# The last 1024 tokens of layer 1 as a seven-product scheme, and probabilities moved through DRAM

## The diff under test

Layer 1 keeps its plain form for the first three tiles. The last two tiles (1024 tokens) are done together in nine periods of seven products, each product six matmuls of 512 columns. All attention is placed beside the first three tiles; the attention output of the last two tiles is kept as plain float32 and split into seven high and low operands. The weights are loaded again, summed and split for each period, into three buffers. The probabilities of a pair are turned in one VectorE instruction of 1024 elements a partition, written to DRAM with one DMA and read back with four, to put the blocks on their partitions. The wait of `w_out`'s preparation and the conversion of the first tile for layer 2 move behind the new periods, the latter from GpSimd to VectorE.

```diff
 EARLY = 4
+PLAIN = 3
...
+COLS = 512
+LATE = N - 2 * COLS
+L1_PERIODS = 3 * C1 // 2
+L1_PRODUCTS = (0, 3, 2, 1, 4, 5, 6)
+PARTS_AT = (0, 1, 3, 2, 4, 5, 6)
+SUMS = (3, 2, 5, 4)
+W_BUFS = 3
+assert LATE == TOK * FIRST_PIECE[PLAIN] and L1_TILES - PLAIN == 2
...
+SPREAD = {1: (2.28, 0.58), 2: (2.50, 6.00)}
+LEAD = {1: 2, 2: 2, 3: 2, 4: 2}
 LAG = {1: (1.16, 0.84), 2: (0.27, 4.48), 3: (1.15, 1.32), 4: (6.41, 1.14)}
 AROUND = {
-    "SP": {"k": ("score", -5.0), "q": ("score", -5.05), "v": ("values", -5.0)},
...
-    "POOL": {"norm": ("score", 4.84)},
+    "DVE": {"max": ("score", 0.18), "invert": ("score", 1.30), "turned": ("values", -2.2), "x_lo": ("values", 1.36)},
+    "POOL": {"norm": ("score", 1.40)},
 }
 STEP_APART = 0.51
-TURN_APART = -0.37
-OF_PAIRS = ("k", "q", "score", "values", "x_hi", "x_lo")
...
+    "ACT": (("part_hi", 0, 7.5), ("part_hi", 1, 8.5), ("ws_hi", 0, 13.5), ("part_hi", 2, 13.8), ("part_hi", 3, 14.4),
+            ("part_hi", 4, 15.0), ("part_hi", 5, 15.6), ("part_hi", 6, 16.2)),
+    "DVE": (("ws_sum", 0, 12.8), ("part_sum", 0, 13.0), ("part_sum", 1, 13.2), ("part_sum", 2, 13.6), ("part_sum", 3, 14.0),
+            ("part_lo", 4, 15.6), ("part_lo", 5, 16.2), ("part_lo", 6, 16.8)),
+    "POOL": (("part_lo", 0, 8.5), ("part_lo", 1, 9.5), ("ws_lo", 0, 13.8), ("part_lo", 2, 14.6), ("part_lo", 3, 15.4)),
+}
+OF_PAIRS = ("k", "q", "score", "turned", "send", "back", "values", "x_hi", "x_lo")
 GROUP_AT = {"PE": 0.42, "ACT": 1.09, "DVE": 1.62}
...
         return float(n - PAIRS)
-    first, last = SPREAD[a]
-    return LAYER1_AT[a - 1] + first + (GROUPS * GROUP[a - 1] - last - first) * u / (PAIRS - 1)
+    if a == 1:
+        first, last = SPREAD[a]
+        return LAYER1_AT[a - 1] + first + (GROUPS * GROUP[a - 1] - last - first) * u / (PAIRS - 1)
+    first, last = SPREAD[2]
+    return LAYER1_AT[1] + first + (LAYER1_AT[PLAIN] - LAYER1_AT[1] - last - first) * (n - 2 * PAIRS) / (ALL_PAIRS - 2 * PAIRS - 1)
...
+    def quads_of(n):
+        at = steps_of(n)[0] % PROBS
+        return pT[:, at:at + 2, :].rearrange("p s (i b q) -> p (s i) b q", i=QUADS // 2, b=2 * NB)
...
+    def outs_by(p):
+        return p + 3 * max(0, p - C1 // 2)
+    def h_out(p, out):
+        f, tile = OUTPUTS[out]
+        return h1[:, p % (C1 // 2) + C1 // 2 * f, LATE + tile * COLS:LATE + (tile + 1) * COLS]
...
+    def send(eng, n):
+        eng.wait_ge(p_flat, n - BY_DVE + 1)
+        if n - BY_DVE >= 2:
+            eng.wait_ge(p_moved[n % 2], moved_by(n - 2))
+        eng.dma_start(p_dram[n % 2], flat[n % 2][:, :, :, :].rearrange("p j b q -> p j (b q)")).then_inc(p_sent[n % 2], 16)
+    def back(eng, n):
+        eng.wait_ge(p_sent[n % 2], 16 * ((n - BY_DVE) // 2 + 1))
+        eng.wait_ge(valued, n - 1)
+        to = quads_of(n)
+        for j in range(QUADS):
+            eng.dma_start(to[j * BLOCK:(j + 1) * BLOCK, :, :, :].rearrange("k i b q -> k i (b q)"),
+                          p_dram[n % 2, :, j, :].rearrange("(i k) c -> k i c", i=QUADS)).then_inc(p_moved[n % 2], 16)
+    def load_raw(eng, p):
+        w, c = divmod(p, C1 // 2)
+        if p < 2:
+            eng.wait_ge(l1_done, GROUPS * (PLAIN - 1))
+        else:
+            eng.wait_ge(ws_lo, 3 * (p - 1))
+        for f in range(2):
+            at = (C1 // 2 * f + c) * P
+            eng.dma_start(wr[:, p % 2, :, f, :], w_dram[w][:, :, at:at + P]).then_inc(raw_in[p % 2], 16)
...
+        load_raw(sp, 2)
+        sp.wait_ge(part_lo, 4)
+        sp.wait_ge(part_lo_dve, 3)
+        for p in range(3, L1_PERIODS):
+            load_raw(sp, p)
...
+                        else:
+                            p = quads_of(n)[:, b % 2 * 2:b % 2 * 2 + 2, (s - first) * NB + x, :]
+                        mm = pe.matmul(o_ps[half_of(h), to:to + BLK], v2[:, s % V_BUFS, b, half_of(h)], p,
+                                       start=True, stop=True, skip_group_check=True)
...
+        def l1_product(p, at):
+            m = L1_PRODUCTS[at]
+            a, c, d = sets[p % 2]
+            if at == 0:
+                pe.wait_ge(ws_lo, 3 * (p + 1))
+                after(pe, l1_out, outs_by(p - 1))
+                if p == 0:
+                    pe.wait_ge(x_copied, ALL_PAIRS - PLAIN_PAIRS)
+                    pe.wait_ge(maxed, NB * ALL_STEPS)
+                elif p == 1:
+                    pe.wait_ge(acc_free[2], all_freed(2))
+            elif at == 2:
+                pe.wait_ge(l1_copied, 3 * p + 1)
+            elif at == 4:
+                pe.wait_ge(l1_copied, 3 * p + 3)
+            elif at == 5:
+                pe.wait_ge(l1_copied, 3 * p + 2)
+            elif at == 6:
+                pe.wait_ge(l1_added, 3 * p + 2)
+            if p == 0:
+                if m < 4:
+                    pe.wait_ge(part_lo, PARTS_AT.index(m) + 1)
+                else:
+                    pe.wait_ge(part_lo_dve, PARTS_AT.index(m) - 3)
+            bank = c if m == 1 else d if m in (3, 5) else a
+            for kc in range(2):
+                for x, (wp, xpart) in enumerate(PASSES):
+                    mm = pe.matmul(bank, ws[p % W_BUFS][:, wp, W_OF[m], kc * P:(kc + 1) * P], xp[m][:, xpart, kc, :],
+                                   start=(m in (0, 1, 3) and kc == x == 0), stop=(kc == 1 and x == 2), skip_group_check=True)
+            mm.then_inc(l1_made, 1)
+        for p in range(L1_PERIODS):
+            for at in range(PRODUCTS):
+                l1_product(p, at)
         pe.wait_ge(wo1_lo, 1)
         with pe.Fori(0, MTILES) as t:
...
+            if n >= PLAIN_PAIRS:
+                a, u = divmod(n, PAIRS)
+                act.activation(x_quarter(u // 2, a - PLAIN)[:, u % 2, :], o_ps[:, 0:COLS], ACT.Copy).then_inc(x_copied, 1)
+                return
             hi(x_of(n, 0), o_ps[:, 0:TOKENS[n // PAIRS]]).then_inc(x_hi, 1)
...
+        def part_high(at):
+            m = PARTS_AT[at]
+            act.wait_ge(x_copied, ALL_PAIRS - PLAIN_PAIRS if m > 1 else PAIRS)
...
+        def ws_high(p, n):
+            to = ws[p % W_BUFS]
+            if n == 0:
+                act.wait_ge(raw_in[p % 2], 32 * (p // 2 + 1))
+                after(act, l1_made, PRODUCTS * (p - W_BUFS + 1))
+                if p in (1, 2):
+                    act.wait_ge(l1_done, GROUPS * PLAIN)
+                if p == 0:
+                    act.wait_ge(x_copied, ALL_PAIRS - PLAIN_PAIRS)
+                hi(to[:, 0, A11:A12 + 1, :].rearrange("p a (k n) -> p (a k) n", n=P), wr[:, p % 2, :, 0, :]).then_inc(ws_hi, 1)
+            elif n == 1:
+                hi(planes(to[:, 0, A22, :]), raw_quarter(p, 1, 1)).then_inc(ws_hi, 1)
+            else:
+                act.wait_ge(ws_sum, 4 * (p + 1))
+                hi(to[:, 0, S1:S4 + 1, :], w_sums[p % W_BUFS][:, :, :]).then_inc(ws_hi, 1)
+        def l1_copy(p, n):
+            a, _, d = sets[p % 2]
+            act.wait_ge(l1_made, PRODUCTS * p + n + 1)
+            act.activation(pu1[:, p % 2, (0, 2, 1)[n], :], (a, d, a)[n], ACT.Copy).then_inc(l1_copied, 1)
         for kind, i in words_of(LOADED_BY_ACT):
             load(act, kind, i)
...
                 hi(to, t_sums[:, (1, 2, 0, 1)[m - 2], :, :]).then_inc(t_hi, 1)
-        act.wait_ge(x_lo, ALL_PAIRS)
-        with act.Fori(0, 1) as t:
-            h1_parts(t)
-        for b in range(3):
-            act.wait_ge(acc_free[b], all_freed(b))
...
-        def turn(n, half):
+        def turn(n):
             first, end = steps_of(n)
             dve.wait_ge(normed, end)
-            dve.wait_ge(valued, n - 1)
+            if n - BY_DVE >= 2:
+                dve.wait_ge(p_sent[n % 2], 16 * ((n - BY_DVE) // 2))
+            if n == BY_DVE:
+                for piece in range(KC):
+                    dve.wait_ge(w_lo[piece], 1)
             at = first % PROBS
-            of = prob[:, at:at + end - first, :, :].rearrange("p s i k -> p (s i) k")
-            to = pT[:, at:at + end - first, :].rearrange("p s (i k) -> p (s i) k", k=SPAN)
-            for i in (2 * half, 2 * half + 1):
-                rows = slice(i * BLOCK, (i + 1) * BLOCK)
-                for j in range(i % 2, i % 2 + 3):
-                    keys = slice(j * BLOCK, (j + 1) * BLOCK)
-                    dve.transpose(to[keys, :, rows], of[rows, :, keys]).then_inc(p_placed, 1)
+            dve.transpose(flat[n % 2][:, :, :, :].rearrange("p j b q -> p b j q"),
+                          prob[:, at:at + 2, :, :].rearrange("p s x (j q) -> p (s x) j q", j=QUADS)).then_inc(p_flat, 1)
...
+        def sum_part(n):
+            b11, b12, b21, b22 = (x_quarter(k, tile) for k in range(2) for tile in range(2))
+            to = x_sums[SUMS[n]][:, :, :]
+            if n == 0:
+                dve.wait_ge(x_copied, ALL_PAIRS - PLAIN_PAIRS)
+                dve.wait_ge(l1_done, GROUPS * (PLAIN - 1) + C1)
+                dve.tensor_tensor(to, b22, b12, ALU.subtract).then_inc(part_sum, 1)
+            elif n == 1:
+                dve.wait_ge(part_sum, 1)
...
+        def ws_sums(p):
+            dve.wait_ge(raw_in[p % 2], 32 * (p // 2 + 1))
```

(178 more changed lines are left out.)

86 lines of the change are left out of this document (61 added, 25 removed).

## The computation

```python
# q, k, v: (4, 8, 576, 64); window 64
attn = softmax(where(mask, q @ k.T / 8, -1e9)) @ v     # per batch and head
x = attn.transpose(0, 2, 1, 3).reshape(2304, 512)
h = max(x @ w1, x @ w2, x @ w3)                        # layer 1: 512 -> 768, three weights
y = h @ moe_w_out                                      # layer 2: 768 -> 512
u = y @ w_in                                           # layer 3: 512 -> 2048
g = where(u >= 1, u, where(u <= -1, 0, (u + 1) ** 2 / 4))
out = g @ w_out                                        # layer 4: 2048 -> 512
```

## Where the time went without the edit

| what | value |
|---|---|
| median time | 734.91 us |
| profiled execution, own time | 734.92 us |
| its span | 733.1 us |
| TensorE busy | 725.4 us, 99% of the span |
| VectorE / ScalarE / GpSimd busy | 367.8 / 314.7 / 309.4 us |
| TensorE's idle time from 50 us to the end | 0.5 us, in one piece |
| granted TensorE clock, every window | 1.00 |
| share of DMA busy, 10 to 50 us | 0.80, at 291 GB/s |
| share of DMA busy, 90 to 130 us | 0.22, at 69 GB/s |
| VectorE, TensorE busy in 130 to 170 us | 29.66 and 40.00 us of 40 |

### Profiler output for the unedited kernel

The page is one execution under the profiler, slowest core; times in us unless marked ns, Lnnn a source line. Parts: engine busy times, 40 slices in busy tenths (PEclk is TensorE's granted clock), DMA queues, the critical chain, the costliest instruction groups (busy, mean ns, idle before and its releaser), DMA issues.

```text
span 733.1 us, 12570 instructions
## 1 busy us (share of the span) xinstructions
PE 725.4 (99%) x4610; PEld 643.4 (88%) x4610; DVE 367.8 (50%) x890; ACT 314.7 (43%) x771; POOL 309.4 (42%) x237
## 2 busy tenths in 40 slices
PE   8999999999999999999999999999999999999998
PEld 6998888888888889999988999988989988998986
DVE  5645785786662122723356334644474452266324
ACT  6855243523500202543445634565444364345332
POOL 4631121111203401763287823767764375268221
PEclk9999999999999999999999999999999999999999
DMA  9844221311002100110011100021110005001302
GB/s 339 304 151 130 67 91 60 110 40 32 27 1 87 58 1 1 59 55 0 0 59 58 55 33 1 1 87 59 57 59 1 1 1 172 1 1 59 116 0 87
DMA packets 24040, 46.17 MB, mean 63 GB/s; under 512 B 2224, under 2 KB 3632, under 8 KB 23984
## 3 DMA queue, kind: packets, MB, share of 16 engines
q1 hardware_dynamic: 23552, 44.97, 17.8%
q10 hardware_dynamic: 432, 0.46, 0.2%
HBM read 37.55 MB, written 7.86 MB: 62 GB/s over the span
## 4 chain that ended last, share of the span: by engine, by line
PE 96%; ACT 1%; DVE 1%; DMA 1%; issue 0%; POOL 0%; ACTq 0%; DVEq 0%
PE wide L687 27%; PE bank L667 24%; PE wide L604 21%; PE wide L638 10%; PE bank L604 9%; PE bank L574 3%; PE wide L547 2%; PE bank L556 1%; DMA q<-q_dram 1%; ACT prob L709 1%; DVE part_in L1053 0%; DVE prob L921 0%; PE wide L611 0%; PE wide L587 0%; ACT pT L724 0%
## 5 line engine op out<-in xcount | busy, mean ns | idle before, releaser
L687 PE MATMUL wide<-w4s,gT 128*128 128x512 f32 x864 | 205.6, 391 | 0.0
L687 PEld LDWEIGHTS wide<-w4s,gT 128*128 128x128 f32 x864 | 161.4, 188 | 32.1 <-POOL gT L1104 0.3
L1104 POOL TENSOR_TENSOR gT<-g,gT 128x384 fp32r<-128x384 f32 x96 | 111.0, 1166 | 174.8 <-ACT gT L704 174.8
L667 PE MATMUL bank<-yT,w3s 128*128 128x384 f32 x1008 | 184.0, 336 | 0.5 <-issue 0.5
L667 PEld LDWEIGHTS bank<-yT,w3s 128*128 128x128 f32 x1008 | 177.1, 188 | 5.2 <-POOL w3s L1104 0.8
L604 PE MATMUL wide<-xT,w 128*128 128x512 f32 (+1 forms) x744 | 158.9, 368 | 0.0
L604 PEld LDWEIGHTS wide<-xT,w 128*128 128x128 f32 x744 | 128.1, 188 | 23.0 <-issue 0.3
L1027 DVE TENSOR_TENSOR pu<-bank,pu 128x384 f32<-128x384 f32 x72 | 40.0, 556 | 172.3 <-PE bank L667 170.5
L1112 POOL TENSOR_TENSOR prob<-prob,row_inv 128x512 f32<-128x512 f32 x36 | 37.3, 1041 | 143.8 <-DVE row_inv L941 143.8
L831 ACT ACTIVATE g_sq<-g_sq,half 128x384 f32<-128x384 f32 x96 | 58.9, 616 | 85.3 <-DVE g_sq L1039 83.4
L709 ACT ACTIVATE prob<-prob,neg_max 128x128 f32<-128x128 f32 x144 | 55.9, 392 | 64.1 <-DVE neg_max L921 64.1
(11 more groups left out here) (61 smaller groups left out, 582.7 us busy)
## 6 DMA issues: line engine op xcount, KB each, us to landing
v<-v_dram SPq DMA_DIRECT2D x36, 256.0 KB, 4.1
raw<-w_dram SPq DMA_DIRECT2D x16, 512.0 KB, 3.5
h<-moe_w_dram SPq DMA_DIRECT2D x12, 384.0 KB, 6.3
k<-k_dram SPq DMA_DIRECT2D x16, 288.0 KB, 4.7
q<-q_dram SPq DMA_DIRECT2D x16, 256.0 KB, 4.7
part_dram<-o_sb SPq DMA_DIRECT2D x12, 256.0 KB, 2.0
part_in<-part_dram SPq DMA_DIRECT2D x2, 1536.0 KB, 6.8
out_dram<-part_in SPq DMA_DIRECT2D x11, 256.0 KB, 2.0
```

The lines of the kernel that those rows point to most:

```text
L667: mm = pe.matmul(bank[:, 0:MTOK], w3s[j % HALF_F][:, wp, W_OF[m], kc * P:(kc + 1) * P], yT[:, m, yp, kc, :], start=(m in (0, 1, 3) and kc ...
L687: mm = pe.matmul(acc4[b], gT[:, k, gp, tb * P:(tb + 1) * P], w4s[pair_f(g) % HALF_F][:, wp, f, :], start=(first and x == 0), stop=(last an ...
L1104: return pool.tensor_tensor(dst, src, high.bitcast(F32), ALU.subtract)
```

## Expected

TensorE, 99% busy, was taken to bound layer 1. From 734.9 us, 12.2 saved, plus 0.6 for weights, 0.5 for hand-overs and 1.5 for DRAM, gave 725.3 us, range 722.2 to 731.5; faster by over 0.2% had chance 0.84.

## Timing with the edit

New time over old: 1.0175, so slower.

| | before | after |
|---|---|---|
| median time | 734.92 us (734.76 to 736.77, 4 runs) | 749.68 us (744.54 to 750.48, 4 runs) |
| profiled execution, own time | 734.92 us | 749.81 us |
| its span | 733.1 us | 747.9 us |
| mean granted TensorE clock of that execution | 1.000 | 0.988 |
| layer 2 begins at | 279.54 us | 295.26 us |

The kernel became slower: the ratio is 1.0175, with a 95% interval of 1.0153 to 1.0196. The loss lies in layer 1: layer 2 begins 15.7 us later, the whole span is 14.8 us longer, and the stages behind layer 1 take 0.9 us less than before.

The account below looks back on a forecast made before the run.

Parts of the forecast that it names:

- the others still keep TensorE fed: Layer 1: named beside the matmul time removed as what counts; TensorE had waited at most 0.5 us after the first 50 us.
- 54 matmuls at 0.227 us, 12.2 us off the path: Last two tiles of layer 1: 432 matmuls, 97.9 us, become 378, 85.7 us, which takes 12.2 us off the path.
- The second period's weights 0.6 us late: Period 1 of the nine: weights ready near 10.1 us while period 0 lasts 9.5 us, costing 0.6 us.
- 0.5 us of hand-overs between products: Inside a product 1.36 us hides a bank copy of 0.59 us; 27 more hand-overs cost about 0.5 us.
- The way through DRAM: Twelve pairs of probabilities: trip 6 to 7 us, order allows at least 6.0, about 8 with attention's matmuls; cost 1.5 us.
- The strongest way to a slower time: Loads and probabilities near 291 GB/s: transfers 2 us late for twelve pairs or more, seven operands delayed too; about 738 us.

## Review

### Why the prediction was wrong

The kernel was forecast at 725.3 us, 9.6 us faster; it took 749.68 us, 14.8 us slower. The change takes 54 matmuls of 0.227 us away from TensorE, and it does so: the nine periods of the new scheme, 42 matmuls each, would last 85.7 us for 97.9 us of plain groups. The main cause of the slower time is that TensorE, which takes its work in a fixed order, found it not ready for 16.3 us between 38 and 300 us, where it had hardly waited before, and ran at a lower clock behind several of these waits. The mean granted clock of 0.988 over a span of 747.9 us is worth 9.0 us of full clock, part of it in the waits themselves. Together they make up most of what was lost, 27.0 us: the 12.2 us saved and 14.8 us more. The proof is a kernel with all the change's work in it and only its places in the orders, the load times and the size of two GpSimd instructions mended: 727.8 us, with 2.9 us of waits in that stretch and the clock at 1.00. In the profiled executions its span is 22.1 us shorter than the changed kernel's, 13.4 us of it fewer waits, and the other 8.7 us are close to what the lower clock had cost. It also lies within the forecast's range, 722.2 to 731.5 us: the saving was right, and the forecast failed on whether the others still keep TensorE fed.

Point by point:

- **54 matmuls at 0.227 us, 12.2 us off the path.** Right. Undisturbed periods of 42 matmuls follow each other every 9.51 us.
- **The second period's weights 0.6 us late, and 0.5 us of hand-overs between products.** Right in kind and small: one wait of 0.2 us for the weights, and with w_out's preparation cut up the nine periods took 86.2 us against 85.7 of matmuls. But the sum had no term for VectorE, whose sums and maxima also stand between the products. Its maxima have both inputs in SBUF, and one that lay beside a GpSimd instruction of 7.10 us took 7.27 us instead of 0.68. TensorE waited 4.7 us for a sum behind it and then took 7.8 us for 24 matmuls that take 5.4 at full clock. Cutting GpSimd's two instructions into twelve took those 7.2 us out of the stage, and the whole kernel fell to 738.43 us, by 11.3 us; as its runs spread over 7.6 us, only the 7.2 us are put down to it.
- **The way through DRAM "mostly hidden", 1.5 us.** This is the step that failed most within the sum: the term was 1.5 us, and TensorE waited 7.4 us ahead of the last step of the attention. The trip was put at 6 to 7 us, and the order was read as allowing about 8. The room was there for four of the five pairs that waited, as TensorE came to them 8.5 to 9.6 us after the write was issued; the last pair had 6.4 us. The trip was sized too short: four of these took 8.5 to 9.7 us, and one took 12.1 us, where the write lay among 1 MB of raw weights and landed after 7.6 us. With the raw weights loaded later the kernel took 744.29 us, 5.4 us less. In its profiled execution the waits were 1.8 us shorter in all and most of the rest was less time at the lower clock, some of it near 50 us, where that kernel is the same as the changed one; so the 5.4 us are not all the weights'.
- **That the others still keep TensorE fed when the attention is packed closer.** Not priced at all outside the way through DRAM. Packing put the scores of one more pair, and their exponentials on ScalarE, ahead of the last copies of turned probabilities; TensorE waited 2.2 us and lost 1.5 us more at the lower clock. With these copies moved ahead the wait became 0.17 us and the kernel took 745.68 us, 4.0 us less, which by itself is not clear of the noise. About 1.2 us more go where scores and values no longer stand together: each change to and from the groups costs 0.23 us (starts 2.81 and 2.86 us apart instead of 2.72), and some five pairs have one more of them.
- **The strongest way to a slower time, "transfers land 2 us late for each of the twelve pairs", 738 us.** The mechanism was seen but not its spread: five of the twelve pairs waited over 0.5 us, 0.6 to 2.5 us each, and the rest of the loss lay elsewhere.

The DRAM trip is nonetheless not the cause of the loss by itself. With it taken out, and the probabilities turned by twelve transposes for each pair, the kernel took 749.89 us, the same: the waits ahead of the attention's last step fell to 1.4 us, and waits of 8.9 us for VectorE in the plain tiles came instead, 4.2 us of them behind one run of twelve transposes. With the other places mended as well the two differ clearly: 727.8 us with DRAM against 738.27 us without it. That is the price of these two arrangements and not of the transposes as such: only the kernel with DRAM had its turn placed earlier, and the twelve transposes, which the kernel before ran in two blocks of six, stood in one block, behind which TensorE again waited 4.2 us.

Three single mends give 11.3, 5.4 and 4.0 us, 20.7 us in all; the kernel with all of them and the earlier turn is 21.9 us below the changed one. Taken by the ratios to the kernel before, which was timed beside each, they are 9.9, 4.3 and 3.7 us, 17.9 us in all, against 19.8 us; so what each is worth is known to a microsecond or two only. What stays open: 2.5 us of waits for VectorE at the end of the plain tiles, where its sums with two SBUF inputs lie beside GpSimd's low parts (one sum of 1024 elements took 3.31 us, another 1.23); cutting these was not tried. About 1.3 us that the profiled execution was already behind at 21 us are not the change's: executions of three kernels that are the same up to there reach the same group of matmuls at 19.8, 19.9 and 21.2 us, the changed kernel's at 21.1 us. The clock's share was not isolated by a run of its own.

### What to carry to other kernels

When TensorE is at 99% and the work beside it is packed closer, price each hand-over in the fixed order, not the busy shares: here 21.9 of the 27.0 us lost came back with no work taken away, some 7 of them by cutting up two GpSimd instructions and the rest by other places in the orders and by the clock that came back with them. Look for VectorE instructions with two SBUF inputs on the path before a long GpSimd instruction is put beside them, and cut that one up. Size a trip through DRAM by the landing times of the traffic that will be there (here 8.5 to 9.7 us for 512 KB out and back, and 12.1 us amid 1 MB of bulk loads), and keep bulk loads in short rows away from it.

### What the runs showed of the hardware that was not expected

- A VectorE maximum over two SBUF inputs, 0.68 us alone (128 partitions by 512 elements), took 7.27 us beside a GpSimd instruction of 7.10 us, and at most 2.77 us beside shorter ones; sums with one input in PSUM kept 0.68 us.
- The same wait of 2.2 us near 50 us was followed by a window at 0.59 of full clock in one execution of the changed kernel, and by none in the kernel with the preparation of w_out cut up, which is the same up to there (36 matmuls in 4.5 us instead of 6.0), nor in the one with the raw weights late (1.00 from 54 to 58 us). Kernels with such waits scatter: 744.5 to 750.5 us and 734.8 to 742.4 us, the mended one 727.6 to 729.7 us.
